# Two visits to each batch's heads, and earlier, more widely spread blocks of the first layer

**Trace summary.** How to read it: one execution, slowest core, us unless ns; L and a number is a source line. 1 busy time by engine, 2 the same in 40 slices (tenths; PEclk the granted TensorE clock), 3 DMA queues, 4 the chain that set the end, 5 groups by cost and what they waited for, 6 DMA issues and landing times.

```text
span 1143.8 us, 21010 instructions
## 1 busy us (share of the span) xinstructions
PE 1105.7 (97%) x7472; PEld 1040.4 (91%) x7472; DVE 760.4 (66%) x1977; ACT 644.6 (56%) x1230; POOL 585.1 (51%) x657
## 2 busy tenths in 40 slices
PE   5999899999999999999999999899999999999998
PEld 4777899999999999999999999898999999999997
DVE  5777677667677677776721014578787777878775
ACT  4877665656566565666533236555555555555554
POOL 4887887676866676667544445312222222222222
PEclk9999999999999999999999999999999999999999
DMA  4454322122212222121010204400101001010000
GB/s 135 131 147 119 104 62 70 51 65 70 59 53 58 60 55 74 48 66 54 20 51 15 88 2 148 153 24 1 56 1 56 1 1 56 1 56 1 28 1 28
DMA packets 72969, 64.81 MB, mean 57 GB/s; under 512 B 26016, under 2 KB 58272, under 8 KB 72864
## 3 DMA queue, kind: packets, MB, share of 16 engines
q1 hardware_dynamic: 67952, 58.45, 17.9%
q10 hardware_dynamic: 4912, 5.01, 1.3%
HBM read 49.28 MB, written 13.63 MB: 55 GB/s over the span
## 4 chain that ended last, share of the span: by engine, by line
PE 84%; DVE 6%; ACT 5%; issue 2%; POOL 1%; DMA 1%; SPq 0%; POOLq 0%; ACTq 0%; DVEq 0%
PE acc L131 8%; PE acc L132 8%; PE acc L133 8%; PE hidden L131 7%; PE hidden L133 7%; PE hidden L132 7%; PE pT L947 6%; PE outs L976 3%; PE outs L977 3%; PE pT L133 3%; PE scores L133 3%; PE pT L131 3%; PE scores L131 3%; PE scores L936 3%; PE pT L132 3%; PE scores L132 3%
## 5 line engine op out<-in xcount | busy, mean ns | idle before, releaser
L540 POOL TENSOR_TENSOR g_lo<-g,g_hi 128x384 fp32r<-128x384 f32 x96 | 97.9, 1019 | 309.4 <-ACT g_hi L571 309.4
L514 POOL TENSOR_SCALAR probs<-probs,inv_sum,flat 128x576 f32<-128x576 f32 x144 | 121.3, 843 | 125.4 <-DVE inv_sum L793 125.0
L131 PE MATMUL hidden<-x_hi,w_hi 128*128 128x256 f32 x576 | 170.6, 296 | 2.5 <-DVE x_lo L818 1.6
L131 PE MATMUL acc<-g_hi,w_hi 128*128 128x256 f32 x576 | 163.9, 285 | 0.2 <-POOL g_lo L535 0.2
L132 PE MATMUL acc<-g_lo,w_hi 128*128 128x256 f32 x576 | 162.9, 283 | 0.0
L133 PE MATMUL acc<-g_hi,w_lo 128*128 128x256 f32 x576 | 162.7, 283 | 0.0
L133 PE MATMUL hidden<-x_hi,w_lo 128*128 128x256 f32 x576 | 162.6, 282 | 0.0
L132 PE MATMUL hidden<-x_lo,w_hi 128*128 128x256 f32 x576 | 162.5, 282 | 0.0
L757 DVE TENSOR_SCALAR_CACHE_REDUCE s_neg<-scores 128x576 f32<-128x576 f32 x126 | 95.0, 754 | 72.1 <-PE scores L937 72.0
L530 POOL TENSOR_TENSOR rg<-rg 128x256 f32<-128x256 f32 x144 | 99.0, 687 | 79.4 <-ACT rg L645 78.5
L571 ACT ACTIVATE pt_hi<-pT 128x640 fp32r<-128x640 f32 x108 | 76.3, 706 | 68.9 <-PE pT L947 65.3
(11 more groups left out here) (116 smaller groups left out, 3103.3 us busy)
## 6 DMA issues: line engine op xcount, KB each, us to landing
k_raw<-kT SPq DMA_DIRECT2D x64, 144.0 KB, 2.9
q_raw<-qT SPq DMA_DIRECT2D x62, 144.0 KB, 3.0
y<-w_in SPq DMA_DIRECT2D x26, 256.0 KB, 2.7
y<-w_out SPq DMA_DIRECT2D x26, 256.0 KB, 3.1
x<-y ACTq DMA_DIRECT2D x9, 512.0 KB, 2.9
x_raw<-x SPq DMA_DIRECT2D x6, 768.0 KB, 4.8
out<-y SPq DMA_DIRECT2D x18, 256.0 KB, 2.3
v_raw<-v SPq DMA_DIRECT2D x32, 128.0 KB, 2.7
```

Source lines behind the costliest of these rows:

```text
L131: pe.matmul(out, a_hi, b_hi, start=first, stop=False, **flags)
L514: pool.tensor_scalar(probs[:, t, :], probs[:, t, :], inv_sum[:, t:t + 1], flat[:, t:t + 1], ALU.mult, ALU.add).then_inc(probs_ready, 1)
L540: pool.tensor_tensor(g2_lo[:, k % GRING, :], g2[:, k % 2, :], g2_hi[:, k % GRING, :].bitcast(F32), ALU.subtract).then_inc(g2_split, 1)
```

**Timings so far.**

| What | Value |
|---|---|
| time of the profiled execution | 1145.62 us |
| its span | 1143.8 us |
| granted TensorE clock | 0.997 of full |
| PE / PEld busy | 1105.7 us (97%) / 1040.4 us (91%) |
| DVE / ACT / POOL busy | 760.4 (66%) / 644.6 (56%) / 585.1 us (51%) |
| PE's first tile waits for the split queries | 8.1 us, at the start |
| first product of the first layer | 121.5 us |
| 140 to 560 us on PE | 483 transposes (5 a tile, 97 tiles); 344 of each kind of second product (4 a step, 86 steps) |
| POOL: normalising a tile, 128x576 | 843 ns, x144 |
| POOL: squaring, and low part of the square, 128x256 | 687 and 747 ns, x144 each |
| POOL: low part of the weights, 128x512, twice a step | 1.28 us each |

**Reference program.**

```python
# q, k, v: (4, 8, 576, 64); x then has 2304 tokens of 512; w_in 512 x 2048, w_out 2048 x 512
scores = scale * np.matmul(q, k.transpose(0, 1, 3, 2))
thresh = np.max(scores, axis=-1, keepdims=True) - tau
scores = np.where(scores >= thresh, scores, -1000000000.0)
attn = softmax(scores)
x = merge_heads(np.matmul(attn, v))          # (2304, 512)
r = np.maximum(x @ w_in, 0.0)
x = (r * r) @ w_out
h = x @ w2_in
out = (h * np.tanh(softplus(h))) @ w2_out
```

**Patch.** The order of the tiles is another: for each batch the four pairs of heads are visited with queries 0 to 255 (4 tiles a pair), and then once more with queries 256 to 575 (5 tiles a pair). The tiles stay 144. At each of the 64 visits of a head its keys are loaded and split, and its values are loaded (and split, from visit 8 on); before, that was done once for each of the 32 heads. Whole tiles are now only those of the first visit to the first batch: 16 tiles, 8 chunks of 256 queries. Queries are loaded by part, and the low part of the queries is computed by VectorE, not GpSimd. The first block begins at slot 22 instead of 40, with a free slot after every 4 steps; the next six have one after every 8 and the last two none. The weights are split in slots 1 to 38. Block 0's input stays on chip, and all other stores of the attention go to memory, one for each chunk. A few small row buffers are packed into one.

```diff
+TB1 = 256
+
+
+
+FIRST = TB1
+REST = SEQ - FIRST
+PAIRS = HEADS // 2
+ROUNDS = BATCH * 2 * PAIRS
+VISITS = 2 * ROUNDS
+
+
+def part_of(k):
+    return k // PAIRS % 2
+
+
+def tiles_in(k):
+    return 4 + part_of(k)
+
+
+START = [sum(tiles_in(e) for e in range(k)) for k in range(ROUNDS)]
+TILES = START[-1] + tiles_in(ROUNDS - 1)
+PLACE = [(k, j) for k in range(ROUNDS) for j in range(tiles_in(k))]
+MIXED = 2
...
+WHOLE_TILES = 4 * PAIRS
+WHOLE_CHUNKS = 2 * PAIRS
+
+CHUNK_AT = [[(1, 0, FIRST), (3, 0, FIRST)], [(MIXED, 0, REST), (4, HD, REST)]]
+COLUMN = [[0, 128, 0, 128], [0, 128, 256, 64, 192]]
...
-Y_ONLY = 12
-
-
-
-BEGIN = [40, 58, 76, 94, 112, 130, 147, 163, 179]
-BESIDE = 6
-STEP_AT = {BEGIN[b] + f + (f // 8 if b < BESIDE else 0): (b, f) for b in range(NB1) for f in range(FT)}
+Y_ONLY = 8
+
+
+
+BEGIN = [22, 42, 60, 78, 96, 114, 132, 150, 166]
+EASE = [4] + [8] * 6 + [FT] * 2
+STEP_AT = {BEGIN[b] + f + f // EASE[b]: (b, f) for b in range(NB1) for f in range(FT)}
+LAST_AT = [BEGIN[b] + FT - 1 + (FT - 1) // EASE[b] for b in range(NB1)]
...
-    pair = last // SEQ * DT + t
-    return 4 * pair + (3 if last % SEQ < 256 else 4)
-
-
-def stores_of(c):
-    return 2 if c % 4 == 2 else 1
+    k = (2 * (last // SEQ) + (0 if last % SEQ < FIRST else 1)) * PAIRS + t
+    return 2 * k + 2
...
-        q_raw = early("q_raw", [P, SEQ])
-        k_raw = early("k_raw", [P, SEQ])
+        q_raw = early("q_raw", [P, 2, REST])
+        k_raw = early("k_raw", [P, 2, SEQ])
 
         v_raw = early("v_raw", [P, 2, QT + 1, HD])
 
-        q_split = early("q_split", [P, 2, SEQ + HD], F32R)
+        q_split = early("q_split", [P, 2, REST + HD], F32R)
...
+        KEYS_AT = {max(START[v // 2] - (1 if v % 2 else 3), 0): v for v in range(1, VISITS)}
+        QUERIES_AT = {s + 1: v for s, v in KEYS_AT.items()}
+        VALUES_AT = {START[v // 2] + (4 if v % 2 else 2): v for v in range(WHOLE_CHUNKS, VISITS)}
+        LOAD_VALUES_AT = {START[v // 2] + (3 if v % 2 else 1): v for v in range(2, WHOLE_CHUNKS + 2)}
+        LOAD_VALUES_AT.update({s: v + 2 for s, v in VALUES_AT.items() if v + 2 < VISITS})
+        WEIGHTS_AT = {5 * f // 2 + 1: f for f in range(FT)}
...
-        SPLIT_AT.update({PER * t + 15: (0, t) for t in range(DT - 1)})
+        SPLIT_AT.update({4 * t + 10: (0, t) for t in range(DT - 1)})
...
+        READ_AT = {LAST_AT[b] + LAG2: b for b in range(NB1)}
...
+            def load_qk(v):
+                u, h, w = v % 2, head_of(v), queries_of(v)
+                at = part_of(v // 2) * FIRST
+                if v >= 2:
+                    sp.wait_ge(k_ready, v - 1)
+                    sp.wait_ge(q_ready, v - 1)
                 for half in range(2):
                     rows = slice(half * HD, (half + 1) * HD)
-                    sp.dma_start(k_raw[rows, :], kT[h * HD:(h + 1) * HD, :]).then_inc(k_loaded, 16)
-                    if h > 0:
-                        sp.dma_start(q_raw[rows, :], qT[h * HD:(h + 1) * HD, :]).then_inc(q_loaded, 16)
-
-            def load_v(h):
-                if 2 <= h < HEADS + 2:
-                    sp.wait_ge(out_ready, 2 * h - 2)
-                if h >= HEADS + 2:
-                    sp.wait_ge(v_ready, h - 1 - HEADS)
-                sp.dma_start(v_raw[:, h % 2, 0:QT - 1, :],
+                    sp.dma_start(k_raw[rows, u, :], kT[h * HD:(h + 1) * HD, :]).then_inc(k_loaded[u], 16)
+                    if v > 0:
+                        sp.dma_start(q_raw[rows, u, 0:w], qT[h * HD:(h + 1) * HD, at:at + w]
+                                     ).then_inc(q_loaded[u], 16)
...
+                if c < WHOLE_CHUNKS:
+                    place = x_raw[h % 2 * HD:(h % 2 + 1) * HD, h // 2, :]
                 else:
-                    begin = x0[rows, at:at + 256]
-                if c % 4 == 0:
-                    sp.dma_start(begin, o[:, 0:256]).then_inc(stored[c % 2], 16)
-                if c % 4 == 1:
-                    sp.dma_start(x0[rows, at + 256:at + 576], o[:, :]).then_inc(stored[c % 2], 16)
-                if c % 4 == 2:
-                    sp.dma_start(begin, o[:, 0:256]).then_inc(stored[c % 2], 16)
-                    sp.dma_start(x0[rows, at + 512:at + 576], o[:, 256:320]).then_inc(stored[c % 2], 16)
-                if c % 4 == 3:
-                    sp.dma_start(x0[rows, at + 256:at + 512], o[:, 0:256]).then_inc(stored[c % 2], 16)
+                    place = x0[h % HEADS * HD:(h % HEADS + 1) * HD, at:at + w]
+                sp.dma_start(place, o_sum[:, c % 2, 0:w]).then_inc(stored[c % 2], 16)
...
-            def split_queries(h, s):
-
-                pool.wait_ge(probs_ready, s)
-                pool.wait_ge(q_high, h + 1)
-                q = q_split[HD:P, h % 2, query_columns(h)]
-                pool.tensor_tensor(q, q_raw[HD:P, :], q.bitcast(F32), ALU.subtract).then_inc(q_ready, 1)
-                pool.wait_ge(q_ready, h + 1)
...
+            def low_queries(v):
+                dve.wait_ge(q_high, v + 1)
+                q = q_split[HD:P, v % 2, query_columns(v)]
+                dve.tensor_tensor(q, q_raw[HD:P, v % 2, 0:queries_of(v)], q.bitcast(F32), ALU.subtract
+                                  ).then_inc(q_ready, 1)
...
-                parts = [(0, P * j)] if j <= MIXED else [(1, P * (j - MIXED))]
-                if j == MIXED:
-                    parts = parts + [(1, 0)]
+                if part_of(p) == 0:
+                    parts = [(0, P * j)] if j < 2 else [(1, P * (j - 1))]
+                else:
+                    parts = [(0, P * j)] if j <= MIXED else [(1, P * (j - MIXED))]
+                    if j == MIXED:
+                        parts = parts + [(1, 0)]
```

More of the change, by code:

```diff
@@ L18, with head_of @@
 SCALE = HD ** -0.5
[L22 to L25, removed]
+TB1 = 256
[12 more added lines that the diff above has]
+MIXED = 2
+def head_of(v):
+    k = v // 2
+    return k // (2 * PAIRS) * HEADS + k % PAIRS * 2 + v % 2
 LAG = 3
 PRING = 4
[L36 to L44, removed]
+WHOLE_TILES = 4 * PAIRS
+WHOLE_CHUNKS = 2 * PAIRS
+CHUNK_AT = [[(1, 0, FIRST), (3, 0, FIRST)], [(MIXED, 0, REST), (4, HD, REST)]]
+COLUMN = [[0, 128, 0, 128], [0, 128, 256, 64, 192]]
 NB1 = TOK // TB1
@@ L76, in chunk_ended, with chunk_at @@
     if 0 <= n < TILES:
-        for c in range(4):
-            if CHUNK_AT[c][0] == n % PER:
-                return 4 * (n // PER) + c
-    return None
+        k, j = PLACE[n]
+        for u in range(2):
+            if CHUNK_AT[part_of(k)][u][0] == j:
+                return 2 * k + u
+    return None
+def chunk_at(c):
+    last, at, w = CHUNK_AT[part_of(c // 2)][c % 2]
+    return START[c // 2] + last, at, w
 def weighing_at(s):
@@ L116, in chunks_before @@
     last = (b + 1) * TB1 - 1
-    pair = last // SEQ * DT + t
-    return 4 * pair + (3 if last % SEQ < 256 else 4)
-def stores_of(c):
-    return 2 if c % 4 == 2 else 1
+    k = (2 * (last // SEQ) + (0 if last % SEQ < FIRST else 1)) * PAIRS + t
+    return 2 * k + 2
 def stored_up_to(c, parity):
-    return 16 * sum(stores_of(d) for d in range(parity, c, 2))
+    return 16 * len(range(parity, c, 2))
 def product(pe, out, a_hi, a_lo, b_hi, b_lo, first, last, **flags):
@@ L182, in attention_and_layers @@
         ident = early("ident", [P, P])
[L183 to L188, removed]
+        rows = early("rows", [P, 5 * PRING + 1])
+        neg_top, thresh, row_sum, flat, inv_sum = (rows[:, e * PRING:(e + 1) * PRING] for e in range(5))
+        tau1 = rows[:, 5 * PRING:]
         attention.close()
@@ L248, in attention_and_layers @@
         pT_tile = pT[:, 0:QT * P].rearrange("p (k q) -> p k q", k=QT)
-        q_loaded = sem("q_loaded")
-        k_loaded = sem("k_loaded")
+        q_loaded = [sem("q_loaded0"), sem("q_loaded1")]
+        k_loaded = [sem("k_loaded0"), sem("k_loaded1")]
         v_loaded = [sem("v_loaded0"), sem("v_loaded1")]
@@ L319, in w_tile, with query_columns, queries_of @@
             return w[:, f * 2 * DM:(f + 1) * 2 * DM]
[L321 to L331, removed]
+        def query_columns(v):
+            if part_of(v // 2) == 0:
+                return slice(0, FIRST) if v % 2 == 0 else slice(2 * HD, 2 * HD + FIRST)
+            return slice(0, REST) if v % 2 == 0 else slice(HD, HD + REST)
+        def queries_of(v):
+            return FIRST if part_of(v // 2) == 0 else REST
+        KEYS_AT = {max(START[v // 2] - (1 if v % 2 else 3), 0): v for v in range(1, VISITS)}
[4 more added lines that the diff above has]
+        WEIGHTS_AT = {5 * f // 2 + 1: f for f in range(FT)}
         SECOND_AT = {BEGIN[-1] + f + 3: f for f in range(FT)}
         SPLIT_AT = {BEGIN[b] - 2 * (DT - t) + 1: (b, t) for b in range(1, NB1) for t in range(DT)}
-        SPLIT_AT.update({PER * t + 15: (0, t) for t in range(DT - 1)})
+        SPLIT_AT.update({4 * t + 10: (0, t) for t in range(DT - 1)})
         SPLIT_AT[BEGIN[0] - 1] = (0, DT - 1)
@@ L368, in load_v @@
+            def load_v(c):
+                if 2 <= c < WHOLE_CHUNKS + 2:
+                    sp.wait_ge(out_ready, c - 1)
```

(103 more changed lines are left out.)

31 lines of the change are left out of this document (8 added, 23 removed).

**After the run.** New time over old: 1.0142, so slower.

The changed kernel takes 1161.24 us (median of 4 runs, 1159.81 to 1162.1) against 1144.99 us of the kernel before on the same chip: ratio 1.0142, 95% interval 1.013 to 1.0155, that is 1.4% slower. The span of the profiled execution is 1158.0 us (before: 1143.8).

A forecast was written before the change was run, and what follows sets the result against it. TensorE was taken to bound the kernel from the first layer's first step on. Removed work of 21 us (13 + 7 + 1), less 8 and 4 us added, left a net gain of 9 us: 1136 us, range 1125 to 1146.

The forecast's parts named there:

- What TensorE's full part costs: From the first step on: 118 ns per 256-column product, 1.8 us a tile; 8 us lost in the first block, GpSimd full.
- The slots ahead of the first step: In the 22 slots before the first step, closer keys and weights lose another 0.2 us each, 4 us.
- The gain from split weighing: Eight chunks of 320 queries weighed split instead of unsplit: 11.8 us instead of 24.8, 13 us less.
- The slots after the first block: After the first block, GpSimd's 3.3 us a slot is hidden behind TensorE's 4.3 us.
- The other side: GpSimd waits for ScalarE before each key split: early slots 3.3 us, first block's 5, about 1149 us; slower 0.14.

**Why the prediction was wrong.**

I forecast 1136 us (1125 to 1146), and it became 1161.2 us against 1145.0 before. The main cause is that the slots ahead of the first step, of which there are now 22 instead of 40, became much slower (a slot is one turn of the software pipeline, with one tile of the attention in each engine's work; a step is a sixteenth of a block of the first layer): in these slots TensorE is not full, so a wait that the second visits add in the fixed order of ScalarE and VectorE, and the longer chain of a split tile, lengthen the slot. The kernel before reached tile 22 (counted from 0) after 70.9 us, the changed one after 90.7 us. Those 19.8 us are more than the 16.2 us by which the kernel became slower.

Point by point:

- **What TensorE's full part costs.** 118 ns for 256 columns and about 1.8 us a tile were read rightly, and the first block, beside which GpSimd is full, took 88.4 us where I had put 82 + 8 = 90. The sum fits better than its reason: with most of GpSimd's splits for the visits with queries 256 to 575 left out the block still took 86.2 us, so these are only 2.2 us of the 8. In the block TensorE idled 7.1 us, 6.2 of them ahead of the weighings.
- **The slots ahead of the first step: the term that failed.** I priced the whole effect of closer keys and weights there at 0.2 us a slot, 4 us in all, so tile 22 would come at about 8 + 22 x 3.0 = 74 us. It came at 90.7: 17 of the 25 us by which I was off. The kernel with two visits, but with steps from slot 40 and all 36 tiles of the first batch weighed unsplit, in plain float32, took 3.2 us a slot instead of 2.7 and 1177.3 us in all; so the second visits, with the queries' low part moved to VectorE, cost 0.5 us a slot. Nearly half of that is one wait: in about every second slot VectorE stood some 1.2 us for ScalarE's copy of the queries, ahead of the mask that releases TensorE's next scores. With the copy a slot sooner those slots went from 3.20 to 2.97 us. The other half stays open in its parts. In the kernel with 3.2 us a slot it was not GpSimd: the chain of waits of these slots holds none of its instructions. Once the copy stood a slot sooner, one stretch of 13 us of the chain did go through GpSimd's low parts of keys and weights and through the queue that issues the transfers.
- **The gain from split weighing.** I counted 13 us for eight chunks that leave the unsplit form. As TensorE's own time this was nearly right: seven of the eight now stand beside steps and took 1.5 us each as forecast, against 3.1 us unsplit; the first, ahead of the steps and at the lower clock, took 2.8 us. That makes 11 us. What I left out is that a split tile has a longer chain (low parts of the probabilities, a moved half, a sum on VectorE), and with no step beside it that chain is the slot. The kernel with two visits and steps from slot 40, whose tiles from 16 on are split, took 1200.1 us, and with the first 36 tiles unsplit 1177.3 us: 1.0 us a tile for the form over 20 tiles. The changed kernel has six such slots, 16 to 22, and they took 26.2 us instead of 16.6.
- **The values behind them.** 2.5 us of those six slots is a wait of ScalarE for the transfer of the first values to be split, for which the schedule leaves only one slot. Their buffer was free at 67.0 us, when the last product that read it had ended, but the transfer was issued at 71.5 us, behind those of the next keys, queries and weights and a store. With the split two slots later, and with the second queries no longer copied behind the third keys, the kernel took 1156.8 us. I had looked at how long the work is, and not at how many slots the new schedule leaves between a load, a copy and their use.
- **The slots after the first block.** I called the added work hidden, 3.3 us a slot on GpSimd against 4.3 us on TensorE. GpSimd's is: with most of what the second visits add there left out, 72 slots took 318.3 us instead of 318.6. Yet 18 slots took 79.6 us instead of 78.2, about 8 us over the 100 tiles that follow. From 230 to 390 us TensorE idles 3.2 us instead of 1.8, which is about half of it. The rest, and what makes the waits longer, stays open.
- **The other side.** I gave slower a chance of 0.14 and named GpSimd waiting for ScalarE ahead of its key splits, with early slots of 3.3 us and a first block at 5 us a slot, 1149 us. By my own rates these figures add up to about 1153 us, not 1149. The place was right in part: from tile 4 to 12 the slots took 3.05 us. The engine was not: from 20 to 66 us GpSimd waited ahead of a key split once, for 0.4 us, and it was VectorE that waited for ScalarE. With most of GpSimd's splits for the visits with queries 256 to 575 left out, the kernel took 1157.2 us, 4 us less.

These terms account for nearly all of the 25 us: 17 ahead of the first step and 8 behind the first block.

What the change was worth where it worked: 18 slots fewer without steps. With two visits, going from a first step in slot 40 to one in slot 22 brought 1200.1 to 1161.2 us. Against a kernel that visits each head once, whose 36 first tiles are all unsplit at 2.7 us and full clock, it loses more than it saves.

**What to carry to other kernels.**

Price a change of schedule by stage: where the busiest engine is full, work added to GpSimd was nearly free here as long as GpSimd had room; where it is not full, a wait that is added in an engine's fixed order can come on top of the slot. Before counting a cheaper form of a product as a gain, look at the chain that its tile goes through with nothing beside it, and not only at the product's own time. Do not add the busy times of groups whose instructions alternate: they overlap. And count the slots between a load, a conversion and their use: one slot fewer was enough to put ScalarE's copy on the chain.

**What the runs showed of the hardware.**

TensorE's granted clock fell in the early slots of the changed kernel (0.91 from 20 to 60 us, 0.87 from 60 to 100), after TensorE had been busy for 4.65 of the first 20 us. It was 0.50 from 80 to 85 us, after TensorE had been busy for 0.74 of the 5 us before. In the kernel with two visits and the first step in slot 40 it was 0.71 over 80 us in which split tiles ran with no steps, at 54.5 us busy by the records; a product of 320 columns then took 0.27 us instead of 0.15, that is the level of 1.2 GHz instead of 2.4. With whole tiles in those slots, 47.5 us busy of 60, it stayed at 1.00. So the lower clock is part of the 1.0 us a tile above; how large a part was not measured by itself. The Trainium skill, "TensorE: Matmul & The Clock Gate", Part 1, says that the gate goes by how busy the engine has been recently, and that the idle state is half rate; the trace agrees with both, with the fall to 0.50 behind those 5 us and with 0.27 against 0.15 us.

A VectorE instruction can be stretched beside GpSimd's splits: one mask of 128x576 took 2.06 us at 105.95 us, while the key and value splits ran on GpSimd, against a mean of 1.00 us, and the 64x256 low part of the queries took from 0.42 to 1.46 us. The 16 masks that take the scores from PSUM instead of SBUF all took 0.82 us. The line is from the timeline of the changed kernel:

```profile
105.95 2.06 DVE L778 SCALAR_TENSOR_TENSOR probs<-s_neg,rows,probs 128x576 f32<-128x576 f32 x1
```

The Trainium skill, "GPSIMD Engine Reference", Specifications, names contention at the memory interfaces that GpSimd shares with VectorE, for VectorE's instructions with two inputs from SBUF, which this mask has. The trace fits that, though with most of GpSimd's splits for the visits with queries 256 to 575 left out the kernel gained only 4 us.
